# One deviation earlier on GpSimd, a weight split shared, thirds outermost in the first product, normalise in halves, and h first in two late tiles

**Profiler page.** One profiled execution on the slowest core, in us unless ns is written; L12 is line 12 of the kernel. 1 busy time (PEld: TensorE's weight loads), 2 busy tenths in 40 slices (PEclk: granted clock), 3 DMA queues, 4 the chain that ended last, 5 costly groups with the idle time before them and its releaser, 6 DMA issues.

```text
span 826.8 us, 12717 instructions
## 1 busy us (share of the span) xinstructions
PE 810.4 (98%) x4976; PEld 728.0 (88%) x4976; DVE 404.0 (49%) x627; ACT 247.6 (30%) x465; POOL 187.7 (23%) x208
## 2 busy tenths in 40 slices
PE   7989999999999999999999999999999999999998
PEld 6878998999999998889888888888888888888887
DVE  7978778778778777642233222223222322322222
ACT  2452343433334333352232222212122222212212
POOL 7653554545436357420000000000000000000000
PEclk9999999999999999999999999999999999999999
DMA  9532252342433425141010101101010101001001
GB/s 283 172 114 79 85 155 88 101 146 78 139 107 110 161 92 161 49 134 43 16 38 1 40 3 36 38 1 39 0 38 0 38 0 38 0 0 39 1 1 39
DMA packets 27169, 55.81 MB, mean 67 GB/s; under 512 B 2560, under 2 KB 16000, under 8 KB 27136
## 3 DMA queue, kind: packets, MB, share of 16 engines
q1 hardware_dynamic: 27136, 55.35, 21.0%
HBM read 45.90 MB, written 9.44 MB: 67 GB/s over the span
## 4 chain that ended last, share of the span: by engine, by line
PE 92%; DVE 3%; issue 2%; POOL 2%; ACT 1%; DMA 0%; POOLq 0%; ACTq 0%; DVEq 0%
PE out_ps L926 6%; PE out_ps L924 6%; PE gate_ps L925 6%; PE gate_ps L926 6%; PE out_ps L925 6%; PE gate_ps L924 6%; PE val_ps L926 6%; PE val_ps L924 6%; PE val_ps L925 6%; PE y_ps L1009 4%; PE h_ps L924 4%; PE h_ps L926 4%; PE h_ps L925 4%; PE lnt_ps L931 3%; PE mlp_ps L924 2%; PE mlp_ps L926 2%
## 5 line engine op out<-in xcount | busy, mean ns | idle before, releaser
L882 DVE TENSOR_TENSOR prod<-gate,val_ps 128x512 f32<-128x512 f32 x71 | 48.8, 688 | 258.4 <-ACT gate L618 258.4
L618 ACT ACTIVATE gate<-gate_ps 128x512 f32<-128x512 f32 x71 | 42.5, 599 | 277.8 <-PE val_ps L926 277.8
L926 PE MATMUL out_ps<-wo_hi,prod_lo 128*128 128x384 f32 x288 | 97.1, 337 | 0.0
L924 PE MATMUL out_ps<-wo_hi,prod_hi 128*128 128x384 f32 x288 | 97.0, 337 | 0.0
L925 PE MATMUL out_ps<-wo_lo,prod_hi 128*128 128x384 f32 x288 | 96.7, 336 | 0.0
L926 PE MATMUL gate_ps<-y_hi,gv_lo 128*128 128x512 f32 (+1 forms) x219 | 86.0, 393 | 0.0
L925 PE MATMUL gate_ps<-y_lo,gv_hi 128*128 128x512 f32 (+1 forms) x219 | 85.8, 392 | 0.0
L924 PE MATMUL val_ps<-y_hi,gv_hi 128*128 128x512 f32 (+1 forms) x219 | 84.7, 387 | 0.0
L926 PE MATMUL val_ps<-y_hi,gv_lo 128*128 128x512 f32 (+1 forms) x219 | 84.6, 386 | 0.0
L924 PE MATMUL gate_ps<-y_hi,gv_hi 128*128 128x512 f32 (+1 forms) x219 | 84.6, 386 | 0.0
L925 PE MATMUL val_ps<-y_lo,gv_hi 128*128 128x512 f32 (+1 forms) x219 | 84.6, 386 | 0.0
(11 more groups left out here) (109 smaller groups left out, 1679.4 us busy)
## 6 DMA issues: line engine op xcount, KB each, us to landing
vrk_sb<-in_vrk SPq DMA_DIRECT2D x24, 576.0 KB, 6.0
rk_sb<-in_rk SPq DMA_DIRECT2D x24, 448.0 KB, 4.2
wq_sb<-in_w SPq DMA_DIRECT2D x24, 227.5 KB, 2.8
y_scratch<-yt_sb SPq DMA_DIRECT2D x36, 128.0 KB, 3.5
y_raw<-y_scratch SPq DMA_DIRECT2D x6, 768.0 KB, 4.3
gv_raw<-in_w_gate_val SPq DMA_DIRECT2D x20, 192.0 KB, 5.9
out<-out_sb SPq DMA_DIRECT2D x5, 768.0 KB, 3.5
wo_raw<-in_w_out SPq DMA_DIRECT2D x1, 2304.0 KB, 8.7
```

Source lines behind the costliest of these rows:

```text
L618: nc.scalar.activation(gate[:, i, :], gate_ps[i][:, :], ACT.Sigmoid).then_inc(gate_ready, 1)
L882: nc.vector.tensor_tensor(prod[:, i, :], gate[:, i, :], val_ps[i][:, :], ALU.mult).then_inc(prod_ready, 1)
L924: nc.tensor.matmul(out_ap, hi, w_hi, start=first, stop=False)
L926: return nc.tensor.matmul(out_ap, lo, w_hi, start=False, stop=last)
```

**Old kernel.**

- median of 3 runs: 829.84 us (828.52 to 829.95)
- the profiled execution's own time: 828.56 us
- its span: 826.8 us
- PE busy: 810.4 us (98%)
- DVE busy: 404.0 us (49%)
- ACT busy: 247.6 us (30%)
- POOL busy: 187.7 us (23%)

**Task.**

```python
for t in range(S):                                       # 4 batches, 8 heads, S = 768, D = 48
    cur = einsum('bhd,bhe->bhde', u[None] * kt, vt)
    y[:, :, t] = einsum('bhd,bhde->bhe', rt, state + cur)
    state = wt[:, :, :, None] * state + einsum('bhd,bhe->bhde', kt, vt)
x = y.transpose(0, 2, 1, 3).reshape(3072, 384)

h = x @ w_in                                             # 384 -> 1024
e = exp(h - max(h)); solu = h * e / (sum(e) + 1e-9)
ln = (solu - mean(solu)) / sqrt(var(solu) + 1e-6) * g_ln
x = ln @ w_out                                           # 1024 -> 384

gate = 1 / (1 + exp(-(x @ w_gate)))                      # 384 -> 1536
out = (gate * (x @ w_val)) @ w_out2                      # 1536 -> 384
```

**Change tried.** The power of step 4 is issued ahead of the products on GpSimd. The last third of w_in_lo is made on GpSimd instead of VectorE, and the first product h goes through the thirds of w_in in the outer loop. Normalise is two instructions of 512 columns, and the two transposes wait for one half each; an mlp1 block waits for the second lnt_lo in its middle. The order of VectorE's first steps, of ScalarE's step 2 and of TensorE's steps 2 and 3 is changed; in those two steps the warm-keeping matmuls go. In steps 21 and 23 TensorE makes h ahead of the first transposes, as in the first four.

```diff
+    def late_ln(n):
+        return isinstance(n, int) and (n < B or (TILES - B <= n < TILES and n % 2 == 1))
...
 gpsimd:
+            def w_in_lo_last():
+                k = KD - 1
+                pool.wait_ge(w_in_hi_made, k + 1)
+                nc.gpsimd.tensor_tensor(w_in_lo[:, k, :], w_in_raw[:, k, :],
+                                        w_in_hi[:, k, :].bitcast(fp32), ALU.subtract).then_inc(w_in_lo_made[1], 1)
+            def invert_deviation(m):
+                at_least(pool, var_ready, m - 1)
+                nc.gpsimd.tensor_tensor(rstd[:, :], var_eps[:, :], minus_half[:, :],
+                                        ALU.pow).then_inc(rstd_ready, 1)
...
                     make_bonus(m, p)
+                if isinstance(m, int) and m == B:
+                    invert_deviation(m)
                 if live(m, 0):
...
+                    if second:
+                        w_in_lo_last()
...
-                if live(m, 2):
-                    at_least(pool, var_ready, m - 1)
-                    nc.gpsimd.tensor_tensor(rstd[:, :], var_eps[:, :], minus_half[:, :],
-                                            ALU.pow).then_inc(rstd_ready, 1)
+                if live(m, 2) and not (isinstance(m, int) and m == B):
+                    invert_deviation(m)
...
-            run_steps(pool, step)
+            run_steps(pool, step, 2)
 scalar, step:
+                if isinstance(n, int) and n == 2:
+                    x_hi_part(n)
+                if live(n, 2) and late_ln(n):
                     lnt_hi_part(n, b, c, 1)
 vector:
             def normalise(m, b):
                 at_least(dve, rstd_ready, m - 1)
-                nc.vector.tensor_scalar(solus[b % 2], solus[b % 2], neg_mean[:, :], rstd[:, :],
-                                        ALU.add, ALU.mult).then_inc(ln_ready, 1)
+                for half in range(2):
+                    part = solus[b % 2][:, half * HALF:(half + 1) * HALF]
+                    nc.vector.tensor_scalar(part, part, neg_mean[:, :], rstd[:, :],
+                                            ALU.add, ALU.mult).then_inc(ln_ready, 1)
...
                 w_in_lo_part(1)
-                w_in_lo_part(2)
                 mask_scores(2)
+                decay_to_end(2, 2)
                 sum_factors(1, 1)
-                decay_to_end(2, 2)
...
                 lnt_lo_part(3, 3, 0)
+                update_state(3, 3)
                 invert_sum(3)
                 make_solu(3, 3)
-                update_state(3, 3)
+                x_lo_part(3)
                 lnt_lo_part(3, 3, 1)
-                x_lo_part(3)
...
+                lnt_lo_part(4, 0, 1)
                 invert_sum(4)
                 make_solu(4, 0)
-                lnt_lo_part(4, 0, 1)
...
+                normalise(4, 0)
                 sum_factors(4, 0)
-                normalise(4, 0)
 vector, step:
+                late = isinstance(m, int) and late_ln(m - 1)
-                if live(m, 3):
+                if live(m, 3) and not late:
                     lnt_lo_part(m, b, 0)
...
-                    lnt_lo_part(m, b, 1)
+                    lnt_lo_part(m, b, 0 if late else 1)
...
                     keep_y(m)
+                if late:
+                    lnt_lo_part(m, b, 1)
 tensor:
                 for k in range(KF1):
+                    if k == KF1 // 2:
+                        at_least(pe, lnt_lo_ready, second_half)
...
+                if isinstance(n, int) and n == 1:
                     for j in range(KD):
+                        if j < KD - 1:
+                            pe.wait_ge(w_in_lo_made[0], j + 1)
+                        else:
+                            pe.wait_ge(w_in_lo_made[1], 1)
+                        for f in range(2):
+                            last = part(f, j)
...
             def transpose_ln_first(n, b, c):
-                at_least(pe, ln_ready, n - 1)
+                at_least(pe, ln_ready, 2 * n - 3)
...
             def transpose_ln_second(n, b):
+                at_least(pe, ln_ready, 2 * n - 2)
 tensor, step:
-                late_ln = isinstance(n, int) and n < B
+                late = late_ln(n)
...
-                    if ramp:
-                        keep_warm(KEEP_WARM // 2)
+                if isinstance(n, int) and n < 2:
+                    keep_warm(KEEP_WARM // 2)
+                if isinstance(n, int) and n == 2:
+                    transpose_y(n)
+                    transpose_ln_second(n, b)
+                    return
+                if live(n, 2) and late:
+                    transpose_ln_second(n, b)
                 if isinstance(n, int) and n == 3:
+                    transpose_y(n)
                     for q in range(2):
                         pe.wait_ge(w_mid_lo_made[q], KF1 // 2)
+                    for block in blocks:
+                        mlp1_block(b, *block)
+                    return
```

More of the change, by code:

```diff
@@ L117, in attention_and_mlps @@
         w_in_hi_made = sem("w_in_hi_made")
-        w_in_lo_made = sem("w_in_lo_made")
+        w_in_lo_made = [sem("w_in_lo_made_dve"), sem("w_in_lo_made_pool")]
         w_mid_scaled = sem("w_mid_scaled")
@@ L559, in step @@
                     if isinstance(n, int) and n == 2:
-                        act.wait_ge(w_in_lo_made, KD)
+                        act.wait_ge(w_in_lo_made[0], KD - 1)
+                        act.wait_ge(w_in_lo_made[1], 1)
                     if isinstance(n, int) and n == 4:
@@ L564, in step @@
                     lnt_hi_part(n, b, c, 0)
-                    if not late_ln:
+                    if not late_ln(n):
                         lnt_hi_part(n, b, c, 1)
@@ L572, in step @@
                                          accum_out=exp_sum[:, :]).then_inc(exp_done, 1)
-                if live(n, 2) and late_ln:
+                if isinstance(n, int) and n == 2:
+                    x_hi_part(n)
+                if live(n, 2) and late_ln(n):
                     lnt_hi_part(n, b, c, 1)
-                if live(n, 0) and not state_ends(n):
+                if live(n, 0) and not state_ends(n) and not (isinstance(n, int) and n == 2):
                     x_hi_part(n)
@@ L692, in w_in_lo_part @@
                 nc.vector.tensor_tensor(w_in_lo[:, k, :], w_in_raw[:, k, :],
-                                        w_in_hi[:, k, :].bitcast(fp32), ALU.subtract).then_inc(w_in_lo_made, 1)
+                                        w_in_hi[:, k, :].bitcast(fp32), ALU.subtract).then_inc(w_in_lo_made[0], 1)
             def w_mid_lo_part(j):
@@ L932, in transpose_ln, with mlp1_block @@
                 last.then_inc(lnt_done, 1)
-            def mlp1_block(b, j, i):
+            def mlp1_block(b, j, i, second_half=0):
                 pair = (b // 2 - 2 + b % 2) % 2
@@ L944, in mlp1_part @@
             def mlp1_part(n, b, c):
-                if b % 2 == 1:
-                    at_least(pe, lnt_lo_ready, 2 * n - 2)
                 for j, i, *_ in mlp1_blocks(b, c):
-                    mlp1_block(b, j, i)
+                    mlp1_block(b, j, i, 2 * n - 2 if b % 2 else 0)
             def w_in_product(n):
@@ L955, in w_in_product, with part @@
                     at_least(pe, squares_done, n - 1)
-                for f in range(2):
+                def part(f, j):
                     cols = slice(f * HALF, (f + 1) * HALF)
+                    return three_pass(h_ps[:, cols], x_hi[:, j, :], x_lo[:, j, :],
+                                      w_in_hi[:, j, cols], w_in_lo[:, j, cols], j == 0, j == KD - 1)
+                if isinstance(n, int) and n == 1:
                     for j in range(KD):
[L959 to L962, removed]
+                        if j < KD - 1:
[4 more added lines that the diff above has]
+                            last = part(f, j)
+                else:
+                    for f in range(2):
+                        for j in range(KD):
+                            last = part(f, j)
                 last.then_inc(h_done, 1)
             def transpose_ln_first(n, b, c):
-                at_least(pe, ln_ready, n - 1)
+                at_least(pe, ln_ready, 2 * n - 3)
                 at_least(pe, lnt_lo_ready, 2 * n - 4)
@@ L1029, in step @@
             def step(n, b, c):
-                late_ln = isinstance(n, int) and n < B
+                late = late_ln(n)
+                blocks = [(j, i, 2 * n - 2 if b % 2 else 0) for j, i, *_ in mlp1_blocks(b, c)]
                 if live(n, 0):
@@ L1036, in step @@
                         keep_warm(KEEP_WARM)
-                if live(n, 2) and not late_ln:
+                if live(n, 2) and not late:
                     transpose_ln_first(n, b, c)
@@ L1054, in step @@
[L1054 to L1060, removed]
+                y_product(n, b)
+                if not state_ends(n):
+                    state_delta(n, b)
+                if isinstance(n, int) and n < 2:
+                    keep_warm(KEEP_WARM // 2)
@@ L1067, in step @@
                     for q in range(2):
```

(11 more changed lines are left out.)

**Estimate beforehand.** TensorE, busy 98% of the span, was taken to bound the kernel, leaving only its idle time and slow stretches to win. The sum was 829.8 - 4.8 + 1.1 = 826.1 us; it predicted 826.2 us, range 823.8 to 828.4.

**Outcome.** The kernel now needs 0.75% more time.

| | before | after |
|---|---|---|
| median | 829.67 us (828.52 to 829.95, 4 runs) | 834.89 us (834.0 to 835.92, 4 runs) |
| the profiled execution's own time | 828.56 us | 834.0 us |
| its span | 826.8 us | 832.2 us |

The ratio is 1.0075, with a 95% interval of 1.0062 to 1.0088: the change makes the kernel slower by 0.6 to 0.9%. From the page of the changed kernel: span, busy time by engine, and the chain's shares.

The account below looks back on a forecast made before the run.

Parts of the forecast that it names:

- the price of the late tiles: Steps 21 and 23: h starts no earlier, and four transposes now behind it add about 0.55 us each, 1.1 us in all.
- The step on the ramp: First 65 us: scores of tile 4 start about 1.5 us earlier, its h product at about 59.9 us, 4.8 us won.
- The two waits that it named: TensorE's early waits, 2.9 us for normalise and 2.0 us for the second lnt_lo, both claimed to go.
- The gain of 0.5 us on VectorE: Ramp: VectorE, 90 to 99% busy from 20 to 50 us, was estimated to gain 0.5 us from the w_in third.
- The risk that was named: Before tile 4's scores: fewer warm-keeping matmuls and a 2 us gap halve TensorE's clock; near 833 us, chance of slower 0.05.

**Why the prediction was wrong.**

The forecast was 826.2 us, within 823.8 to 828.4 us, and faster; the kernel took 834.89 us, 0.75% slower (0.62 to 0.88%).

**The main cause** is that normalise in halves makes x_lo (the low part of the first product's input, made on VectorE behind normalise) late in the two late tiles, steps 21 and 23, where the first product h was moved ahead and now waits for nothing but x_lo. In the trace these two steps lose 6.15 us, more than the whole 5.4 us by which the span grew. With normalise made whole again in these late steps alone, and h first kept, the kernel took 829.25 us, a ratio of 1.0003 (0.9994 to 1.0013) to the kernel before; with x_lo put ahead of normalise instead, and the halves kept, it took 827.44 us, 0.9984 (0.9975 to 0.9994).

**The step that failed: the price of the late tiles, 1.1 us.** The forecast said that h first starts no earlier there, since VectorE still makes x_lo behind normalise, and that the four transposes, now behind h, add about 0.55 us in each tile. The mechanism was right as far as it went: with normalise whole, each late step lost 0.63 us in the trace. What the step left out is that the change also splits that normalise, so h starts later, not merely no earlier. GpSimd runs its gv_hi and gv_lo parts at the same time; the whole instruction took 0.97 us there before, the two halves 1.83 us, of which the second, beside gv_lo, took 1.21 us; with no GpSimd instruction beside them the two halves took 1.00 us elsewhere. x_lo came 0.87 us later, and TensorE's wait before h was 2.20 us. Behind such a wait the granted clock fell to its lower level, and eight of 18 h matmuls started every 0.43 instead of 0.23 us. Six extra matmuls in the wait kept the clock at 1.00, and the loss of a step went from 3.1 to 1.5 us: 1.6 us of each step is the clock. Behind a wait of 1.34 us, with normalise whole, the clock did not fall. So the two parts are not additive: with h put back behind the transposes in these steps the kernel took 831.05 us, with normalise whole 829.25 us, and each removes most of the loss in the median, because each shortens the same wait. With h first alone, on the kernel before, the time was 832.73 us; of its 2.07 us a step, 1.4 us was a wait for the second lnt_lo that the changed kernel avoids by waiting in the middle of a block.

**The step on the ramp, the first 77 us, failed too.** The forecast put 4.8 us of gain there: VectorE, rid of a third of the w_in_lo split, would gain 0.5 us, the scores of tile 4 would start about 1.5 us earlier, and h behind them would no longer wait for normalise. The two waits that it named, 2.9 us for normalise and 2.0 us for lnt_lo, did go. But the scores of tile 4 started 2.66 us later, at 62.00 us, behind a wait of 3.49 us for GpSimd's r product, the h product behind them at 65.52 instead of the forecast 59.9 us, and tile 5 was 0.70 us late instead of 4.8 us early. The gain of 0.5 us on VectorE is the term that the trace contradicts: VectorE reached its scan for tile 4 2.69 us later than before. Made on GpSimd in 2.77 us, the third held up VectorE's scan (2.23 us instead of 1.23) and moved the end of GpSimd's own product for the factors from 19.75 to 23.72 us; VectorE's step that makes y ready for its transposes came 0.9 us later, TensorE waited 2.48 us for it, and its h product ran in part at the lower clock, so VectorE had that product 2.2 us later (its maximum starts at 36.48 instead of 34.28 us). Then the normalise that was moved ahead lay across GpSimd's k product, 2.25 us instead of 1.42. That this chain delays the scores is read from the traces; with the third put back on VectorE alone the time was 833.98 us, 1.0063 (1.0046 to 1.0079) against 1.0075 (1.0062 to 1.0088), and the intervals overlap, so its worth in a typical run stays open.

**Not foreseen: 1.45 us won in the steady part.** From tile 5 to tile 21 the changed kernel gains 0.18 us in every second step. In the step of tile 13 the first transposes follow the scores by 1.53 us, where they followed by 1.65 us before, which is 0.12 of the 0.18 us. That the first half of normalise releases them earlier was read from the traces and not tried by itself.

**The risk that was named came near the time by luck.** The forecast's other side was that the missing warm-keeping matmuls and a gap of about 2 us before the scores of tile 4 could hold TensorE at half clock through two h products, for a time near 833 us. In part this happened: behind the wait of 2.48 us about six of 18 h matmuls of tile 1 ran at the lower clock, and behind the gap of 3.49 us the scores of tile 4 (2.08 us instead of 1.16) and the first five h matmuls did. But the kernel before had a slow start of tile 4's h product too, and neither product was slow throughout. With the same matmuls removed and the first wait at 1.71 us (the w_in third back on VectorE), the clock stayed at 1.00 from 30 to 40 us; whether the removed matmuls would have kept it up behind 2.48 us was not tried. What the forecast did not price is the clock in the late tiles, 3.2 us in all, where no warm-keeping matmul was removed.

**The sum:** in the traced execution the ramp gave +0.7 instead of -4.8 us, the steady part -1.45 instead of 0, the late tiles +6.15 instead of +1.1 us. The ramp is the least certain of the three: three other traces with the same ramp, two of them of the slowest of ten executions, had tile 5 2.2 to 2.9 us behind the kernel before. An estimate of its usual worth comes from the medians. With x_lo first the kernel is 1.67 us ahead of the kernel before; the late tiles give 1.0 and the steady part 1.45 us of gain, so the ramp costs about 0.8 us. With normalise whole late, 0.14 us behind, the same sum gives 0.3 us.

**What to carry to other kernels.**

When a product is moved ahead of another wait, follow every operand it now waits for, and on that operand's engine look at all that stands ahead of it, with the change's other parts applied: here one part of the change lengthened normalise, and another had made TensorE wait for x_lo, which stands behind it. Splitting an instruction to release its first half early also lets a neighbour engine in between; price it by the instruction that follows the last piece (here x_lo, 0.87 us later), not by the first half. A wait of TensorE is to be counted with what the clock does behind it, which here about doubled the loss of a late step, from 1.5 to 3.1 us.

**What the runs showed of the hardware.**

VectorE and GpSimd did not merely slow each other, they took turns: the scan of 1.23 us that started 1.14 us before the end of GpSimd's third took 2.23 us, a scan of 1.24 us that met the last 0.79 us of GpSimd's product took 1.89 us, and GpSimd's product of 1.0 us took 1.94 us beside a scan. The Trainium skill, "SBUF — State Buffer", section "SBUF: two separate sides", states that the two engines' shared port pair is "an **exclusive lock**, not a bandwidth split" and that the loser is blocked for the whole instruction; these three rows agree within 0.2 us. What had not been expected is the consequence for a split: the whole normalise kept its 0.97 us beside gv_hi and gv_lo and GpSimd's gv_lo took 1.33 us, while with the halves gv_lo took 1.05 us and the second half 1.21 us.

The clock's answer was not in proportion to one wait: behind a wait of 2.20 us it fell to half for eight matmuls, behind 1.34 us it stayed at 1.00, and behind two shorter waits in one step (0.60 and 0.95 us, with h put back behind the transposes) it fell in the profiled execution.
